# Attention stage of a fused kernel: pooled queries transposed one block per step, their high and low parts split on the SBUF side

### What is the reference?

```
B, H, S, D = 4, 8, 1152, 64
q_pool = q.reshape(B, H, S // 2, 2, D).mean(axis=3)      # 576 pooled queries a head
scores = D ** -0.5 * q_pool @ k^T                        # 576 x 1152 a head
attn   = softmax(scores)                                 # row max taken off, + 1e-9 in the sum
out    = attn @ v                                        # then x = heads side by side -> mixer -> experts
```

### What does the change do?

The q side of the preparation is rebuilt.

- POOL adds the two q rows once, each sum written twice side by side (`q_sums[:, tile, 0:2, :]`), 512 elements a partition for head 0 and 640 for head 1 with the shared tile. It no longer makes q_parts. The remainder rows of both heads are loaded with head 1.
- The PE turns one block of these doubled sums in each step, as a tenth transpose, into the free columns 384 to 511 of ring[1] (`turn_q`), 9 a pair in place of 20. The block is for tile n+5, so it is made three steps ahead of its scores.
- DVE copies 512 columns of ring[1] to `mid` in place of 384. ACT makes the high part of the last 128 columns from `mid` (`q_high`), DVE the low part by subtracting that from `mid` at the end of its step (signal q_low). Both inputs of this subtraction are in SBUF. q_t is now one array over the nine tiles, with zeros written once for the shared tile.
- `misc` holds k jobs and folds alone: 6 prep jobs a pair, all in slot 1, all evicted by ACT. DVE evicts none.
- The adding of 1e-9 to the row sums goes from DVE to POOL (`add_eps`, between the high and the low part of `mid`, in steps 1, 3, 6 and 8).
- PE waits before the scores also for q_low, and before the step's transposes in two places for the q sums.

```diff
+            def sum_q(par, j):
+                pool.wait_ge(q_loaded[par], (16 + 32 * par) * (j + 1))
...
+                nc.gpsimd.tensor_tensor(q_sums[:, tiles], a, b, ALU.add).then_inc(s["split_done"], 1)
+            def add_eps(g):
+                cols = slice(FOLDS[g][0], FOLDS[g][-1] + 1)
+                nc.gpsimd.tensor_scalar(row_eps[:, cols], row_sum[:, cols], 1e-9, None, ALU.add
+                                        ).then_inc(s["eps_done"], 1)
...
                 high(pt_h[:, 3:6, cols], src, s["mid_step"])
+                for g in range(len(FOLDS)):
+                    if FOLDS[g][-1] == n:
+                        add_eps(g)
                 pool.wait_ge(s["mid_step"], highs)
                 low(pt_l[:, 3:6, cols], src, pt_h[:, 3:6, cols], s["mid_split"])
...
     EXTRAS = {
-        0: (("prep", 1, 3), ("prep", 1, 4)),
-        1: (("fold", 2), ("prep", 1, 5)),
+        0: (None, ("prep", 1, 2)),
+        1: (("fold", 2), None),
         2: (None, ("fold", 3)),
-        3: (("prep", 0, 0), ("prep", 0, 1)),
-        4: (("prep", 0, 2), ("prep", 0, 3)),
-        5: (("prep", 0, 4), ("prep", 0, 5)),
+        3: (None, ("prep", 0, 0)),
+        4: (None, ("prep", 0, 1)),
+        5: (None, ("prep", 0, 2)),
         6: (("fold", 0), None),
-        7: (("prep", 1, 0), ("prep", 1, 1)),
-        8: (("fold", 1), ("prep", 1, 2)),
+        7: (None, ("prep", 1, 0)),
+        8: (("fold", 1), ("prep", 1, 1)),
     }
...
+                if piece:
+                    mm = turn_q(ring[c][:, CK:CK + P], (n + AHEAD_Q) % NT)
                 mm.then_inc(s["turned"], 1)
...
+            def q_high(tile, n):
+                i = (n + AHEAD_Q) % NT
+                act.wait_ge(s["mid_done"], tile + 1)
+                nc.scalar.copy(q_piece(0, i), q_turn_of(mid[n % 3][:, CK:CK + P], i)).then_inc(s["q_high"], 1)
...
-                nc.vector.tensor_copy(mid[n % 3][:], ring[1][:, 0:CK]).then_inc(s["mid_done"], 1)
+                width = CK + P if has_piece(n, after) else CK
+                nc.vector.tensor_copy(mid[n % 3][:, 0:width], ring[1][:, 0:width]).then_inc(s["mid_done"], 1)
...
+                if has_piece(n, after):
+                    i = (n + AHEAD_Q) % NT
+                    dve.wait_ge(s["q_high"], tile + AHEAD_Q + 1)
+                    nc.vector.tensor_tensor(q_piece(1, i), q_turn_of(mid[n % 3][:, CK:CK + P], i),
+                                            q_piece(0, i).bitcast(F32), ALU.subtract).then_inc(s["q_low"], 1)
```

More of the change, by code:

```diff
@@ L212, in extra @@
             pair = j + 1 if n >= AHEAD else j
[L213 to L216, removed]
+            return job + (pair, "prep_evac", prep_number(pair, *job[1:]) + 1)
         if n < AHEAD and not before:
@@ L219, in extra @@
         pair = j - 1 if n < AHEAD else j
[L220 removed]
+        return job + (None, pair, "fold_evac", 4 * pair + job[1] + 1)
     def extra_before(j, n, slot, before, after):
@@ L348, in split_k @@
                 else:
-                    pool.wait_ge(s["pool_step"], 4 * head + 1)
+                    pool.wait_ge(s["pool_step"], 2 * head + 1)
                     low(k_parts[par][:, :, DH:2 * DH], k_nat[par][:], k_parts[par][:, :, 0:DH], s["pool_step"])
[L352 to L366, removed]
+            def sum_q(par, j):
+                pool.wait_ge(q_loaded[par], (16 + 32 * par) * (j + 1))
+                pool.sem_inc(s["pool_go"], 1)
+                tiles = slice(par * SHARED, par * SHARED + SHARED + par)
+                a, b = (q_nat[par][:, 0:SHARED + par, r].unsqueeze(2).to_broadcast([P, SHARED + par, 2, DH])
+                        for r in range(2))
+                nc.gpsimd.tensor_tensor(q_sums[:, tiles], a, b, ALU.add).then_inc(s["split_done"], 1)
[3 more added lines that the diff above has]
+                                        ).then_inc(s["eps_done"], 1)
             def split_v(par, head, j, part):
@@ L380, in _ @@
                     split_k(par, par, 0, part)
-                for part in range(3):
-                    split_q(par, par, 0, part)
+                sum_q(par, 0)
             split_v(0, 0, 0, 0)
@@ L394, in step @@
                 elif n == 1 and after:
[L395 to L398, removed]
+                    sum_q(0, j + 1)
                 elif n == 3:
@@ L407, in step @@
                 elif n == 5 and after:
[L408 to L411, removed]
+                    sum_q(1, j + 1)
                 elif n == 8 and after:
@@ L443, in prep, with turn_q @@
             def prep(par, m, bank=misc):
[L445 to L453, removed]
+                for i in range(3):
+                    mm = nc.tensor.transpose(bank[:, i * P:(i + 1) * P], k_parts[par][:, 3 * m + i].bitcast(F32),
+                                             ident)
                 mm.then_inc(s["prep_done"], 1)
+            def turn_q(out, i):
+                return nc.tensor.transpose(out, q_sums[:, i].rearrange("p s d -> p (s d)"), ident)
             def fold(g):
@@ L466, in do_extra @@
                     return
-                kind, what, m, number, _, _ = job
+                kind, what, m, pair, _, _ = job
                 last = extra_before(j, n, slot, before, after)
@@ L471, in do_extra @@
                     if m == 0:
-                        pe.wait_ge(s["split_done"], 2 * (j + 1) + what + 1)
+                        pe.wait_ge(s["split_done"], 2 * pair + what + 1)
                     prep(what, m)
                 else:
-                    pe.wait_ge(s["acc_evac"], number + 2)
+                    pe.wait_ge(s["acc_evac"], 4 * pair + what + 2)
                     fold(what)
@@ L514, in _ @@
             pe.wait_ge(s["split_done"], 1)
[L515 to L530, removed]
+            for m, bank in enumerate((misc, acc, ring[0])):
+                prep(0, m, bank)
+            for i in range(SHARED):
+                mm = turn_q(ring[1][:, i * P:(i + 1) * P], i)
+            mm.then_inc(s["q_turned"], 1)
+            pe.wait_ge(s["prep_evac"], PREP)
+            pe.wait_ge(s["q_low"], SHARED)
+            for c in range(NC):
+                mm = score(0, c)
+            mm.then_inc(s["scores_done"], 1)
+            pe.wait_ge(s["split_done"], 2)
+            prep(1, 0, ring[2])
+            pe.wait_ge(s["neg_done"], 1)
+            for c in range(NC):
+                mm = score(1, c)
+            mm.then_inc(s["scores_done"], 1)
+            prep(1, 1)
+            turn_q(acc[:, 0:P], SHARED).then_inc(s["q_turned"], 1)
+            pe.wait_ge(s["q_low"], SHARED + 1)
+            pe.wait_ge(s["prep_evac"], PREP + 1)
+            pe.wait_ge(s["cleared"], 2)
             def step(j, n, before, after):
@@ L595, in acc_out @@
                 nc.scalar.copy(out_t[:, a:b], acc[:, 0:b - a]).then_inc(s["acc_evac"], 1)
-            for m in range(PREP + 3):
-                prep_evac(m // PREP, m % PREP, m, first_banks[m % len(first_banks)])
-            for n in range(2):
-                exp(n, n)
+            for m, bank in enumerate((misc, acc, ring[0])):
+                prep_evac(0, 0, m, bank)
+            act.wait_ge(s["q_turned"], 1)
+            nc.scalar.copy(q_t[:, 0, 0:SHARED].rearrange("p s c -> p (s c)"), ring[1][:]
+                           ).then_inc(s["q_high"], SHARED)
+            prep_evac(0, 1, 0, ring[2])
+            exp(0, 0)
+            prep_evac(0, 1, 1)
+            act.wait_ge(s["q_turned"], 2)
+            nc.scalar.copy(q_piece(0, SHARED), q_turn_of(acc[:, 0:P], SHARED)).then_inc(s["q_high"], 1)
+            exp(1, 1)
             def step(j, n, before, after):
```

120 lines of the change are left out of this document (61 added, 59 removed).

### What does the profiler show before the change?

The page is one execution under the profiler, slowest core; times in us unless marked ns, Lnnn a source line. Parts: engine busy times, 40 slices in busy tenths (PEclk is TensorE's granted clock), DMA queues, the critical chain, the costliest instruction groups (busy, mean ns, idle before and its releaser), DMA issues.

```text
span 1210.3 us, 23735 instructions
## 1 busy us (share of the span) xinstructions
PE 1125.0 (93%) x7465; PEld 1033.2 (85%) x7466; DVE 764.4 (63%) x1457; ACT 568.7 (47%) x1044; POOL 538.8 (45%) x597
## 2 busy tenths in 40 slices
PE   6999999999999999999689899999938999799997
PEld 5999999999999999999679798989926787677785
DVE  4888888889889888889633254444623523452532
ACT  4666666666666676666242333324304421432311
POOL 6777777777787777775210001010224400440400
PEclk9999999999999999999789999999958999899999
DMA  5545442354543345543230104020235521531110
GB/s 189 143 145 155 138 138 100 100 155 145 155 136 123 90 127 146 155 116 97 85 94 1 40 1 147 1 74 1 75 110 212 176 81 38 220 110 44 35 41 25
DMA packets 68110, 125.94 MB, mean 104 GB/s; under 512 B 8238, under 2 KB 19630, under 8 KB 68080
## 3 DMA queue, kind: packets, MB, share of 16 engines
q1 hardware_dynamic: 38720, 53.01, 14.2%
q10 hardware_dynamic: 23376, 52.59, 13.9%
q0 software_dynamic: 5984, 19.95, 4.8%
HBM read 69.25 MB, written 57.33 MB: 105 GB/s over the span
## 4 chain that ended last, share of the span: by engine, by line
PE 39%; DVE 4%; DMA 3%; ACT 2%; issue 2%; POOL 0%; DVEq 0%; ACTq 0%; SPq 0%; POOLq 0%
PE second_ps L1610 10%; PE first_ps L1602 8%; PE wide L913 7%; PE tall L913 5%; PE tall L982 2%; PE smalls L982 2%; PE ht_ps L1594 1%; DMA w_raw<-moe_w 1%; DMA rows_in<-sorted_tokens 1%; PE xt_ps L1587 1%; DVE spatial_l L1268 1%; DVE val L1264 1%; ACT spatial_h L1132 1%; DVE w_l L1739 0%; PE smalls L1039 0%
## 5 line engine op out<-in xcount | busy, mean ns | idle before, releaser
L639 DVE TENSOR_SCALAR_CACHE_REDUCE probs<-scores 128x1152 f32<-128x1152 f32 x144 | 195.5, 1358 | 61.3 <-PE scores L484 60.3
L484 PE MATMUL scores<-k_t,q_t 128*128 128x384 f32 x960 | 202.3, 348 | 1.3 <-DVE probs L639 1.3
L583 ACT ACTIVATE probs<-probs,neg_max 128x1152 f32<-128x1152 f32 x144 | 181.7, 1262 | 0.0
L614 ACT CAST pt_h<-ring 128x384 fp32r<-128x384 f32 x288 | 138.6, 481 | 73.9 <-PE ring L491 68.0
L507 PE MATMUL acc<-pt_h,v_parts 128*128 128x256 f32 (+1 forms) x576 | 169.1, 316 | 0.6 <-DVE pt_l L705 0.6
L491 PE MATMUL ring<-consts,probs 128*128 128x128 f32 x1296 | 165.4, 273 | 0.7 <-DVE pt_l L705 0.7
L484 PEld LDWEIGHTS scores<-k_t,q_t 128*128 128x128 f32 x960 | 161.2, 189 | 2.2 <-DVE probs L639 2.1
L507 PE MATMUL acc<-pt_l,v_parts 128*128 128x256 f32 (+1 forms) x576 | 157.2, 295 | 0.0
L340 POOL TENSOR_TENSOR pt_l<-mid,pt_h 128x384 fp32r<-128x384 f32 x144 | 145.6, 1011 | 12.0
L491 PEld LDWEIGHTS ring<-consts,probs 128*128 128x128 f32 x1296 | 146.4, 142 | 2.4 <-DVE pt_l L705 1.8
L705 DVE TENSOR_TENSOR pt_l<-ring,pt_h 128x384 fp32r<-128x384 f32 x288 | 145.8, 548 | 0.0
(11 more groups left out here) (226 smaller groups left out, 2542.8 us busy)
## 6 DMA issues: line engine op xcount, KB each, us to landing
sorted_tokens<-pad_row ACTq DMA_DIRECT2D x16, 2570.0 KB, 12.6
x_and_u<-moe_w POOLq DMA_DIRECT2D x10, 1024.0 KB, 6.1
k_nat<-k SPq DMA_DIRECT2D x32, 288.0 KB, 2.7
v_nat<-v SPq DMA_DIRECT2D x32, 288.0 KB, 4.5
q_nat<-q SPq DMA_DIRECT2D x32, 256.0 KB, 2.9
w_raw<-moe_w ACTq DMA_DIRECT2D x3, 2048.0 KB, 12.5
rows_in<-sorted_tokens SPq DMA_DIRECT2D x23, 257.0 KB, 2.6
x_heads<-x_pair SPq DMA_DIRECT2D x16, 256.0 KB, 4.2
```

The lines of the kernel that those rows point to most:

```text
L484: mm = nc.tensor.matmul(scores[:, c, 0:CK], q_t[par][:, side, t * P:(t + 1) * P], k_t[par][:, c * CK:(c + 1) * CK], start=(i == 0), stop=( ...
L583: nc.scalar.activation(probs[n % 3][:], probs[n % 3][:], ACT.Exp, bias=neg_max[:, n % 3:n % 3 + 1], scale=-1.0, accum_out=row_sum[:, n:n + ...
L614: nc.scalar.copy(pt_h[:, 3 * c:3 * c + 3, n * P:(n + 1) * P], ring[c][:, 0:CK].rearrange("p (i r) -> p i r", i=3)).then_inc(s["high_done"], 1)
L639: nc.vector.tensor_scalar(probs[n % 3][:], scores[:, :, 0:CK], -0.5 * DH ** -0.5, None, ALU.mult, ALU.min, accum_out=neg_max[:, n % 3:n % ...
```

### How fast was the old version?

| what | value |
|---|---|
| median of the runs | 1211.71 us |
| the profiled execution's own time | 1212.04 us |
| its span, first to last instruction | 1210.3 us |
| PE / PE weight loads, busy share of the span | 93% / 85% |
| DVE / ACT / POOL, busy share of the span | 63% / 47% / 45% |
| attention, from the first instruction to the last x_pair | about 589 us |
| mean granted clock of the PE | 0.968 |

### What was expected?

The PE bounds the kernel before; then DVE would, at 29.8 + 6.7 = 36.5 us a pair, period 36.6 with 0.1 of waits. Loop +14.2, ends -3.0: +11.2 on 1212.04, median 1223.0 us, range 1186 to 1232.

### Faster or slower?

Faster: a run takes 0.67% less time than it did.

The changed kernel takes 1204.41 us (median of four, 1203.09 to 1205.2) against 1211.78 beside it: ratio 0.9933, 95% interval 0.9916 to 0.995. It is faster by 0.7%, where 1223.0 and slower was forecast.

A forecast was written before the change was run, and what follows sets the result against it.

The forecast's parts named there:

- PE: PE work per pair falls from 34.4 to 33.0 us, with new transposes at 1.0; floor about 33.3.
- DVE is held by POOL: DVE's q subtraction, with two SBUF inputs, stands until POOL's running instruction ends; 6.7 us a pair.
- 1, 2, 3, 6, 7, 8 are free steps, in which DVE waits about 1.0 (0.96, and a little more where the eps addition stands ahead of the low part): In six steps POOL's low part starts 0.05 us before DVE's q subtraction, which waits about 1.0; sum 6.0 a pair.
- Rival 1: POOL's eps addition lets DVE go first in steps 1, 3, 6, 8: 1187 us in full, chance 0.13.
- half-won case: DVE wins the race with POOL in only half of steps 1, 3, 6, 8: 1205 us, chance 0.15.
- Size of the holds: DVE's q subtraction waits 0.96 us in a free step; 0.35, 0.18 and 0.16 in steps 0, 4 and 5.
- DVE without contention: DVE's own work in a pair, nine steps at 27.4 plus 2.4 of fold work: 29.8 us.
- the 0.1 allowed: DVE's remaining waits for the PE, added to its 36.5 us a pair: 0.1, giving a period of 36.6.
- Rival 1's sum: With DVE first in steps 1, 3, 6, 8, DVE comes to 33.8 us a pair, 34.2 with the PE's unevenness.
- The ends: Outside the loop's 15 pairs: -1.3 us at the start and -1.7 in the last pair, together -3.0.
- The sign: Whole kernel slower, chance 0.54, against 0.38 for faster by over 0.2% and 0.08 for within 0.2%.
- turning point: DVE's nine q subtraction waits adding up to 5.6 us a pair would give the old period of 35.67.

The follow-up runs named there:

- second experiment: The changed kernel with POOL's eps addition moved behind the low part of mid: 1218.57 us, ratio 1.0055 to the kernel before.
- the third: The changed kernel plus an unused two-column POOL addition between high and low part of mid in the five steps without eps addition: 1197.04 us.
- first experiment: The changed kernel with DVE's q subtraction reading its first input from ring[1] in PSUM, not mid in SBUF: 1185.97 us.
- last experiment: The changed kernel with the q subtraction reading ring[1] in PSUM and POOL's eps addition moved behind the low part of mid: 1190.17 us.

### Why was the prediction wrong, point by point?

- **PE.** Work 33.0 forecast, 33.4 measured; floor 33.3 forecast, 33.96 in the kernel where it bounds. Right in kind, 0.4 to 0.7 too low. Part of it is the price of the new transposes: 1.0 forecast, but their weight loads (L455) are 141 ns each, 9 x 0.141 = 1.27, and don't get down to the 0.113 that was reckoned from L491.
- **DVE is held by POOL.** Right, and shown: 1.11 against 0.28 with two SBUF inputs, 0.28 with one, in the same place. The rule as the Trainium skill puts it ("SBUF — State Buffer", "Who interferes with whom") says that a VectorE instruction with two SBUF inputs contends with a GpSimd instruction that reads SBUF, and that one with at most one SBUF input doesn't, outside the modes in which it uses both of its ports. Both halves hold here: L725 and L727 differ in one input only. A single SBUF input is not enough by itself, though: the eps addition of the kernel before has one and stands too (L651, 0.98 at 333.69). No run here shows in which mode it ran.
- **The step that failed: "1, 2, 3, 6, 7, 8 are free steps, in which DVE waits about 1.0 (0.96, and a little more where the eps addition stands ahead of the low part)".** In 1, 3, 6 and 8 DVE waits nothing. The prediction set the addition down as a little more delay for DVE; in fact it lets DVE in, because POOL's low part, at 1.49 by the sum, comes after the subtraction and not 0.05 ahead. The second experiment undoes just this and gives 1218.57, slower than before; the third gives it to the other steps too and is faster by 7. Rival 1 named the mechanism, with 0.13 and 0.15, and the measured time lies at its half-won case (1205), but by coincidence: all four races are won, for which it had 1187.
- **Size of the holds.** 0.96 forecast for a free step; measured 1.03 - 0.20 = 0.83 between starts (309.98 to 311.01 against 313.81 to 314.01). A held subtraction ends 0.14 to 0.15 after POOL's instruction (328.00 + 1.02 against 328.05 + 1.11), less than its own length of 0.28. Where POOL is late the error goes the other way: 0.35, 0.18 and 0.16 forecast for steps 0, 4 and 5, against 0.80, 0.90 and 0.13 in the pair shown. In the second experiment's kernel, with all holds, they come to 9 x (0.977 - 0.28) = 6.3 a pair, 0.4 below the forecast. Without them and 0.28 of waits for scores, 35.82 - 6.3 - 0.28 = 29.2 is left, where the prediction had 29.8 for DVE without contention. The two are 1.0 together; less the 0.2 by which DVE waited longer than the 0.1 allowed, that is the difference between 36.6 and 35.82.
- **Rival 1's sum.** 34.2 a pair with all races won; 35.00 measured. Its holds come to 4.0, measured 3.5, so they are not what is missing (nor are they the same ones: it had step 1 stand for 0.7, which stands for nothing, and step 0 for less than the 0.80 measured). It allowed 0.4 above DVE's own work for waits; DVE waits 2.05 for scores, and the PE stands 1.6. In the pair shown DVE's waits are 0.89, 0.20, 0.24 and 0.73, behind the short subtractions of steps 1, 5, 6 and 8, and none behind the held ones of 0, 2, 4 and 7. Of the PE's standing, 0.47 and 0.16 in that pair are for POOL and ACT, and two waits stand behind a hold:

```profile
312.49 0.99 PEld L484 LDWEIGHTS scores<-k_t,q_t 128*128 128x128 f32 x6 [0.26 <-issue]
...
329.61 0.31 PEld L450 LDWEIGHTS misc<-consts,k_parts 128*128 128x128 f32 x3 [0.36 <-DVE x_pair L693]
```

  The first starts as the `less_scores` of 311.01 has ended, which the hold of step 2 put off; the second waits for the fold's scaling behind the hold of step 7. With the holds gone the PE's standing falls to 0.5, while DVE's wait grows to 3.8 (first experiment). That what is lost in one step can't be made good in the next, with a single scores buffer between the two engines, fits these rows, but was not tested by itself.
- **The ends.** -3.0 forecast, +1.1 measured. The first scores do start 1.5 sooner (12.47 against 13.95), but the first fill is 0.3 later, as steps 0 to 2 of the first pair carry holds as well (1.10 at 22.37). The last pair lost its two held additions and gained nothing: from its fill to the last x_pair 25.1 us against 24.6.
- **POOL's cover.** The prediction has no term for a wait of the PE for POOL. There is one, 0.44 a pair, in step 5 for the low part of step 4.

The sign went wrong on a race of 0.05 us that the text had seen and given to POOL. Its turning point was 5.6 us of holds a pair; 6.7 were found, 3.5 measured.

The version with one SBUF input beats both kernels: 1185.97 us, 2.1% below before (interval 1.9% to 2.4%).

### What carries over to other kernels?

Before a DVE instruction is given a second SBUF input, look at what POOL runs in that place; one input left in PSUM was worth 18 us here. Where two engines reach for the same thing within 0.1 us of each other, neither outcome is a forecast: price both, and look at every small instruction that stands just ahead of either. Standing taken off one engine turns into time only down to its partner's work: 3.5 us a pair off DVE gave 1.04 here.

### What did the runs show of the hardware that was not expected?

- A POOL addition of two columns (0.22 us) between two larger instructions moves who goes first: DVE, arriving 0.04 behind its start, is through in 0.28, and POOL's next starts 0.29 after the addition did (305.68, 305.72, 305.97). That is POOL's own pace and not DVE's doing: in the first experiment, where DVE's subtraction has one SBUF input, it is 0.30 as well (303.75 and 304.05).
- A waiting DVE instruction is hardly delayed by what POOL has queued next: POOL's next instruction starts at 310.90 beside the held subtraction of 309.98, which still ends at 311.09, 0.15 behind the one that held it.
- The same PE work, six score matmuls at the start of an execution, took 2.26 us in three of the nine profiled executions (second, third and last experiment) and 1.28 to 1.31 in the others. In the last experiment's it went on for three groups, to about 23 us, and put the first fill 3.7 us later than in the first experiment's. The granted clock of these stretches is recorded as 1.00 in both. The cause stays open.
